# Token-mix weights: loaded in 32x32 squares and turned by VectorE in the last feed-forward chunk, through a DRAM scratch for all tiles

### What does this kernel compute?

```python
x = attention(q, k, v)                                  # (2, 768, 512)
x = x + relu(layer_norm(x) @ w_ch1) @ w_ch2             # feed-forward
theta = x @ w_theta
zr, zi = x * cos(theta), x * sin(theta)
y = einsum('ts,bsd->btd', w_tok_r, zr) + einsum('ts,bsd->btd', w_tok_i, zi)
u = x + y
out = u + relu(u @ w_ch)
```

### What was edited?

The loads of a tile are cut into squares: eight transfers of 96 KB (four for each of the two matrices) put each 32x32 square where a turn of squares by VectorE gives the full turn. At steps 33 to 44 of the feed-forward, one half tile (real or imaginary) a step, VectorE turns 128x768 from `tok_raw` to `tok_flat`, ScalarE makes the high half and VectorE the low half in `tokT[0]`, and ScalarE's queue sends the half tile to the scratch. TensorE's turns of the token weights are gone. In the mix all 12 tiles are fetched from the scratch, where before the first 6 were made in place and saved, and the last 6 fetched. The first result of the mix goes into bank 4 instead of bank 2.

```diff
+    tok_flat = at("tok_flat", [P, S], F32, XT + 28672)
+    TOK_FIRST = 2 * FT + 1
+    def tok_step(s):
+        n = s - TOK_FIRST
+        return (n // 2, n % 2) if 0 <= n < 2 * ST else None
+    def y_bank(m):
+        return ps_y[m % 2] if m else banks[4]
...
 # SyncE
             def load_tok(m, slot):
                 if past(m, 2):
-                    sp.wait_ge(tok_turned, 4 * (m - 1))
+                    sp.wait_ge(tok_turned, 2 * (m - 1))
                 for ri, w in enumerate((w_tok_r, w_tok_i)):
-                    sp.dma_start(tok_raw[:, slot, ri], w[bass.ds(m % ST * P, P), :]).then_inc(tok_in[slot], 16)
-            sp.wait_ge(mm1_done, 2 * FT)
-            load_tok(0, 0)
-            load_tok(1, 1)
+                    rows = w[bass.ds(m * P, P), :].rearrange("(ti r) (c sj cc) -> sj r c ti cc", r=SQUARE, sj=P // SQUARE, cc=SQUARE)
+                    for sj in range(P // SQUARE):
+                        sp.dma_start(tok_raw[SQUARE * sj:SQUARE * (sj + 1), slot, ri].rearrange("p (c ti cc) -> p c ti cc", c=ST, cc=SQUARE),
+                                     rows[sj]).then_inc(tok_in[slot], 16)
             for m in range(2 * FT + 2, STEPS):
                 load_w(m, m % 2)
+                if m == 2 * FT + 2:
+                    sp.wait_ge(mm1_done, 2 * FT)
+                    load_tok(0, 0)
+                if m == 2 * FT + 3:
+                    load_tok(1, 1)
+                if tok_step(m - 2) is not None and tok_step(m - 2)[1] and tok_step(m - 2)[0] + 2 < ST:
+                    load_tok(tok_step(m - 2)[0] + 2, tok_step(m - 2)[0] % 2)
+            def fetch_tok(m, slot):
+                if m == 0:
+                    for ri in range(2):
+                        sp.wait_ge(tok_saved[ri], 16 * ST)
+                if m == 1:
+                    sp.wait_ge(mm1_done, STEPS)
+                    sp.wait_ge(mm2_done, STEPS - 2)
+                if m >= 2:
+                    sp.wait_ge(y_done, m - 1)
+                sp.dma_start(tokT[slot][:, :, :, :].bitcast(F32).rearrange("p a c n -> p (a c n)"), tok_split[m % ST]).then_inc(tok_back[slot], 16)
...
 # ScalarE, in step s: relu_high(s), save_tok of step s-1, w_high(s+2), z_high or trig, tok_high of step s
+            def tok_high(m, ri):
+                act.wait_ge(tok_turned, 2 * m + ri + 1)
+                if past(m, 1):
+                    act.wait_ge(tok_saved[ri], 16 * m)
+                c = ST * ri
+                act.activation(tokT[0][:, 0, c:c + ST], tok_flat[:, :].rearrange("p (c n) -> p c n", c=ST),
+                               ACT.Copy).then_inc(tok_hi, 1)
+            def save_tok(m, ri):
+                act.wait_ge(tok_lo, 2 * m + ri + 1)
+                act.dma_start(tok_split[m].rearrange("p (a c n) -> p a c n", a=2, c=2 * ST)[:, :, ST * ri:ST * (ri + 1)],
+                              tokT[0][:, :, ST * ri:ST * (ri + 1)].bitcast(F32)).then_inc(tok_saved[ri], 16)
...
 # TensorE: tok_turn is gone from the last feed-forward step and from mix_step
-            def tok_turn(m, slot, ri):
-                ...
-                for g in range(2):
-                    turn(tok_bank(m, ri, g), lambda k: tok_raw[:, slot, ri, (3 * g + k) * P:(3 * g + k + 1) * P],
-                         3).then_inc(tok_turned, 1)
             def mix_tokens(m, slot, half):
-                if m < ST:
-                    pe.wait_ge(tok_lo, 4 * m + 2 * half + 2)
-                elif half == 0:
-                    pe.wait_ge(tok_back[slot], 16 * ((m - ST) // 2 + 1))
                 if half == 0:
+                    pe.wait_ge(tok_back[slot], 16 * (m // 2 + 1))
...
                     if m == 0:
                         pe.wait_ge(zs_lo, 2 * ST)
-                        pe.wait_ge(x2_done, TT - CT + 1)
+                        pe.wait_ge(h_lo, STEPS - 1)
...
 # VectorE, in step s: (angles), tok_turn, hidden_low(s), tok_low
+            def tok_turn(m, ri):
+                if ri == 0:
+                    dve.wait_ge(tok_in[m % 2], 128 * (m // 2 + 1))
+                if m or ri:
+                    dve.wait_ge(tok_lo, 2 * m + ri)
+                dve.transpose(tok_flat[:, :], tok_raw[:, m % 2, ri]).then_inc(tok_turned, 1)
+            def tok_low(m, ri):
+                dve.wait_ge(tok_hi, 2 * m + ri + 1)
+                c = ST * ri
+                dve.tensor_tensor(tokT[0][:, 1, c:c + ST], tok_flat[:, :].rearrange("p (c n) -> p c n", c=ST),
+                                  tokT[0][:, 0, c:c + ST].bitcast(F32), ALU.subtract).then_inc(tok_lo, 1)
```

More of the change, by code:

```diff
@@ L276, in turn_banks @@
         return banks[6][:, 0:2 * P], banks[7][:, 0:2 * P]
-    def tok_bank(m, ri, g):
-        return banks[g] if m else banks[4] if g == 0 else banks[6 - ri]
+    def tok_step(s):
[3 more added lines that the diff above has]
+        return ps_y[m % 2] if m else banks[4]
     def uT_of(m):
@@ L405, in load_tok @@
                 if past(m, 2):
-                    sp.wait_ge(tok_turned, 4 * (m - 1))
+                    sp.wait_ge(tok_turned, 2 * (m - 1))
                 for ri, w in enumerate((w_tok_r, w_tok_i)):
-                    sp.dma_start(tok_raw[:, slot, ri], w[bass.ds(m % ST * P, P), :]).then_inc(tok_in[slot], 16)
-            sp.wait_ge(mm1_done, 2 * FT)
-            load_tok(0, 0)
-            load_tok(1, 1)
+                    rows = w[bass.ds(m * P, P), :].rearrange("(ti r) (c sj cc) -> sj r c ti cc", r=SQUARE, sj=P // SQUARE, cc=SQUARE)
+                    for sj in range(P // SQUARE):
+                        sp.dma_start(tok_raw[SQUARE * sj:SQUARE * (sj + 1), slot, ri].rearrange("p (c ti cc) -> p c ti cc", c=ST, cc=SQUARE),
+                                     rows[sj]).then_inc(tok_in[slot], 16)
             for m in range(2 * FT + 2, STEPS):
                 load_w(m, m % 2)
+                if m == 2 * FT + 2:
[15 more added lines that the diff above has]
+                sp.dma_start(tokT[slot][:, :, :, :].bitcast(F32).rearrange("p a c n -> p (a c n)"), tok_split[m % ST]).then_inc(tok_back[slot], 16)
+            fetch_tok(0, 0)
             sp.wait_ge(w_hi, STEPS)
@@ L417, in _ @@
             sp.dma_start(ch_raw[:, :, :], ch_v).then_inc(ch_in, 16)
[L419 to L434, removed]
+            for m in range(1, TT):
                 fetch_tok(m, m % 2)
@@ L741, in _ @@
                 relu_high(s)
+                if tok_step(s - 1) is not None:
+                    save_tok(*tok_step(s - 1))
                 if s + 2 < STEPS:
@@ L747, in _ @@
                     trig(i - CT)
[L749 to L755, removed]
-                for g in range(2):
[L757 to L761, removed]
+                if tok_step(s) is not None:
+                    tok_high(*tok_step(s))
             def uT_high(m):
@@ L781, in mix_step @@
                     x2T_high(TT - LATE + j)
-                if j + 1 < ST:
-                    tok_high(j + 1, (j + 1) % 2, 0)
                 if j >= 1:
@@ L788, in mix_step @@
                     zs_high(1)
-                if j + 1 < ST:
-                    tok_high(j + 1, (j + 1) % 2, 1)
                 if j < LATE:
                     trig(TT - LATE + j)
-            tok_high(0, 0, 0)
-            tok_high(0, 0, 1)
             act.wait_ge(ch_in, 16)
@@ L974, in x2_turn @@
                 pe.wait_ge(xT_lo, ln_before)
-                if t == TT - CT:
-                    pe.wait_ge(tok_lo, 2)
                 if past(t, 1):
@@ L1095, in _ @@
                 project(s - 1, 0)
-                if s == STEPS - 1:
-                    tok_turn(0, 0, 0)
                 project(s - 1, 1)
@@ L1104, in _ @@
             project(STEPS - 1, 1)
-            tok_turn(0, 0, 1)
             def mix_tokens(m, slot, half):
-                if m < ST:
-                    pe.wait_ge(tok_lo, 4 * m + 2 * half + 2)
-                elif half == 0:
-                    pe.wait_ge(tok_back[slot], 16 * ((m - ST) // 2 + 1))
                 if half == 0:
+                    pe.wait_ge(tok_back[slot], 16 * (m // 2 + 1))
                     if m >= 2:
@@ L1123, in mix_tokens @@
                         pe.wait_ge(zs_lo, 2 * ST + c + 1)
-                    mm = three(ps_y[slot][:, :], lambda a: tokT[slot][:, a, c], lambda b: zs[:, b, c],
+                    mm = three(y_bank(m)[:, :], lambda a: tokT[slot][:, a, c], lambda b: zs[:, b, c],
                                c == 0, c == 2 * ST - 1)
@@ L1163, in mix_step @@
                     x2_turn(TT - LATE + j, TT)
-                if j + 1 < ST:
-                    tok_turn(j + 1, (j + 1) % 2, 0)
                 if 1 <= j < TT:
@@ L1171, in mix_step @@
                     theta(TT - LATE + j)
-                if j + 1 < ST:
-                    tok_turn(j + 1, (j + 1) % 2, 1)
                 if 1 <= j < TT:
@@ L1426, in _ @@
                     reduce_angle(i - CT)
+                if tok_step(s) is not None:
+                    tok_turn(*tok_step(s))
                 hidden_low(s)
+                if tok_step(s) is not None:
```

(9 more changed lines are left out.)

### Where does the old version spend its time?

How to read it: one execution, slowest core, us unless ns; L and a number is a source line. 1 busy time by engine, 2 the same in 40 slices (tenths; PEclk the granted TensorE clock), 3 DMA queues, 4 the chain that set the end, 5 groups by cost and what they waited for, 6 DMA issues and landing times.

```text
span 535.0 us, 9219 instructions
## 1 busy us (share of the span) xinstructions
PE 523.8 (98%) x3600; PEld 429.4 (80%) x3600; DVE 215.2 (40%) x586; ACT 200.7 (38%) x406; POOL 210.5 (39%) x186
## 2 busy tenths in 40 slices
PE   7998999999999999999999999999999999999998
PEld 7676877777778788888878888888888887888886
DVE  4788643354431451524243131324454433721112
ACT  2767545444534263435252433332332331400000
POOL 3125735434438555647465937441311120000000
PEclk9999999999999999999999999999999999999999
DMA  9979989322143223132163222220444435535511
GB/s 182 169 182 200 182 180 198 102 80 80 40 158 118 80 79 99 59 119 61 58 196 119 79 80 86 72 87 32 176 178 176 178 137 217 216 138 180 199 53 40
DMA packets 93491, 67.76 MB, mean 127 GB/s; under 512 B 57288, under 2 KB 82120, under 8 KB 91720
## 3 DMA queue, kind: packets, MB, share of 16 engines
q1 hardware_dynamic: 91474, 64.26, 42.0%
q0 software_dynamic: 800, 2.62, 1.3%
q10 hardware_dynamic: 1174, 0.29, 0.4%
HBM read 54.13 MB, written 12.58 MB: 125 GB/s over the span
## 4 chain that ended last, share of the span: by engine, by line
PE 90%; DVE 4%; SPq 2%; DMA 2%; POOL 1%; issue 1%; ACT 1%; DVEq 0%; POOLq 0%
PE bank L808 78%; PE bank L814 4%; PE bank L882 3%; PE bank L918 3%; PE bank L897 2%; DVE x L1386 1%; SPq L337 1%; DMA out<-y_out 1%; PE bank L845 1%; DMA vwin<-in_v 1%; POOL vwin L502 1%; SPq L304 0%; DVE hs L1392 0%; DVE low L1246 0%; PE bank L828 0%
## 5 line engine op out<-in xcount | busy, mean ns | idle before, releaser
L808 PE MATMUL bank<-w2s,hs 128*128 128x512 f32 x576 | 144.8, 397 | 0.5 <-DVE hs L1392 0.5
L808 PE MATMUL bank<-xT,w1s 128*128 128x512 f32 (+1 forms) x588 | 139.9, 384 | 0.0
L808 PEld LDWEIGHTS bank<-w2s,hs 128*128 128x128 f32 x576 | 105.5, 188 | 22.8 <-DVE hs L1392 1.0
L808 PEld LDWEIGHTS bank<-xT,w1s 128*128 128x128 f32 x588 | 106.3, 188 | 20.7 <-DVE xT L1320 0.2
L522 POOL TENSOR_TENSOR w1s<-w_raw,w1s 128x512 fp32r<-128x512 f32 x47 | 61.4, 1307 | 131.0 <-ACT w2s L654 130.7
L808 PE MATMUL bank<-zs,tokT 128*128 128x512 f32 x432 | 103.5, 393 | 0.3 <-DVE x L1386 0.3
L808 PEld LDWEIGHTS bank<-zs,tokT 128*128 128x128 f32 x432 | 80.1, 188 | 16.7 <-issue 0.5
L1392 DVE SCALAR_TENSOR_TENSOR hs<-bank,hs 128x512 fp32r<-128x512 f32 x48 | 33.1, 690 | 133.1 <-ACT hs L707 133.1
L707 ACT ACTIVATE hs<-bank 128x512 fp32r<-128x512 f32 x48 | 28.6, 597 | 121.9 <-PE bank L808 121.9
L524 POOL TENSOR_TENSOR w2s<-w_raw,w2s 128x512 fp32r<-128x512 f32 x48 | 63.6, 1325 | 0.0
L540 POOL TENSOR_TENSOR zraw<-x,turn_k 128x512 f32<-128x512 f32 x12 | 15.5, 1288 | 60.7 <-ACT turn_k L680 60.7
(11 more groups left out here) (116 smaller groups left out, 532.0 us busy)
## 6 DMA issues: line engine op xcount, KB each, us to landing
w_raw<-in_moe_w_ch SPq DMA_DIRECT2D x96, 256.0 KB, 3.0
tok_split<-tokT SPq DMA_DIRECT2D x6, 1536.0 KB, 5.4
tokT<-tok_split SPq DMA_DIRECT2D x6, 1536.0 KB, 6.5
vwin<-in_v SPq DMA_DIRECT2D x15, 176.0 KB
out<-y_out POOLq DMA_DIRECT2D x10, 256.0 KB, 3.5
tok_raw<-in_moe_w_tok_r SPq DMA_DIRECT2D x6, 384.0 KB, 3.1
tok_raw<-in_moe_w_tok_i SPq DMA_DIRECT2D x6, 384.0 KB, 3.8
qk_nat<-in_k SPq DMA_DIRECT2D x10, 192.0 KB, 3.6
```

The source lines that it names most:

```text
L808: mm = pe.matmul(dst, lhs(a), rhs(b), start=first and i == 0, stop=last and i == 2)
```

### How fast was the old version?

| | |
|---|---|
| time, median of 3 runs | 539.4 us (537.4 to 539.56) |
| profiled execution | 536.74 us, span 535.0 us |
| PE busy | 523.8 us (98%) |
| PEld busy | 429.4 us (80%) |
| DVE busy | 215.2 us (40%) |
| ACT busy | 200.7 us (38%) |
| POOL busy | 210.5 us (39%) |
| granted TensorE clock | 1.00 |
| DMA packets | 93491, of them 57288 under 512 B |
| chain that ended last | PE 90%, DVE 4%, SP's queue 2%, DMA 2% |

### Did it help?

The edit cost 1.8% of the run time.

The changed kernel took 548.06 us (median of 4 runs, 546.29 to 549.57) against 538.4 us of the kernel before in the same runs: a ratio of 1.018, 95% interval 1.013 to 1.023. It is slower by 1.8%. The profiled execution took 546.29 us, with a span of 544.5 us.

What follows compares the result with a forecast made beforehand. The prediction took TensorE, busy 98% of the span at full granted clock, to set the end. From 539.4 us it took 9.0 for removed turns and added 1.0 for queue delay: 531.2 us predicted, range 528.5 to 537.

Steps and rivals of the forecast that it cites:

- What TensorE is spared: Token-weight turns leaving TensorE, mostly in the mix: twelve groups of six removed, saving 9.0 us, all on the path.
- VectorE and ScalarE have room: Added work in feed-forward steps: VectorE's turn 1.3 us, low half 1.1 us, no wait expected; ScalarE stays under its step.
- The squares in the queue: Ahead of the next feed-forward weights: a tile's eight squares take about 5 us to send; 1 us allowed.
- The way to the other side: Squares delay feed-forward weights; TensorE waits 3 us in four steps, 12 us, ending at 542 us; slower by over 0.5%: 0.06.
- The fetches: In the mix: fetches of 1.5 MB take 6.5 us and have over 10 us in every step.

### Why was the prediction wrong?

The forecast was 531.2 us with a range of 528.5 to 537 (its sum, 539.4 - 9.0 + 1.0, gives 531.4); the kernel took 548.06 us, 1.8% slower than before.

The main cause: in the feed-forward's third chunk SyncE's queue sent eight 32x32-square transfers ahead of the next feed-forward weights, and only after waiting for VectorE's turn. That closed a ring (turn, eight sendings, weights' landing, ScalarE's splits, VectorE's low halves, next turn) whose four rounds took 17.2, 16.8, 19.9 and 16.7 us where TensorE needs 12.5 us for the same two steps. With the squares sent one weight load later, and nothing else changed, the kernel took 528.06 us, 1.8% faster than before.

- **What TensorE is spared.** Forecast: twelve groups of turns, 9.0 us. Right: 7.8 us in the mix and 1.7 us ahead of it and at its start, 9.4 us in all. With the squares sent one weight load later the span was 526.4 us against 535.0 us before, and the time 0.982 of before.
- **VectorE and ScalarE have room.** Forecast: the turn takes 1.3 us, the low half 1.1 us, no wait. The turn took 0.97 us, the low half 0.96 to 2.07 us. The conclusion held for the work itself: with the whole of it kept, and the loads made two transfers of 384 KB a tile, TensorE did not wait from 280 to 370 us and the kernel took 528.3 us. What the forecast missed is that this work is a link between the queue's waits.
- **The squares in the queue.** Forecast: about 5 us to send, ahead of the next weights, "which eats most, not all, of that slack", 1 us allowed. This is the step that failed. The term sized as 1 us measured 18.4 us: TensorE waited 12.3 us and worked 6 us longer at a lower clock. Sending took 5.5 us for the first two tiles and 6.4 to 7.4 us for the four that are sent after a wait for a turn, not 5; and the sending was set against one step's slack, where it is a link of a ring. Once late, the weights delay ScalarE's token half, that delays the next turn, and that the next squares, so the lateness does not fall back to zero between tiles. With the same 768 KB a tile in the same place, two transfers of whole rows gave 528.3 us and eight gave 541.6 us. To see it, one had to add the durations round the loop and compare them with two steps of TensorE, not to compare each piece with the slack beside it.
- **The way to the other side.** The prediction named it as 3 us of waiting for each of four loads, 12 us in all, and gave a slower kernel 6 chances in 100. The waits came to 12.3 us, in three places of 4.33, 2.25 and 5.69 us. That the sum is so near is luck: each transfer was to cost one wait of its own, but what was lost is the lateness of a ring, 16.1 us by the last wait. Left out was also the clock: in the stretches after the waits the granted clock was 0.6, 0.5 and 0.5 (0.5 is the lower level, 1.2 GHz, against 2.4 GHz), and the next twelve products took 4.62, 4.47 and 5.24 us in place of 2.88 us. After the first two waits this only filled time that TensorE would have waited for the ring; after the last it cost 2.4 us.
- **The fetches.** Forecast: 1.5 MB in 6.5 us, no wait in any tile of the mix. Right: 6.6 us to land, and in the whole mix TensorE waited 0.2 us, for VectorE and not for a fetch.

TensorE after the second and the third wait, in the changed kernel:

```profile
334.76 4.47 PE L817 MATMUL bank<-xT,w1s 128*128 128x512 f32 x12 [2.25 <-POOL w2s L534]
...
353.56 5.24 PE L817 MATMUL bank<-th,x2T 128*128 128x512 f32 x12 [5.69 <-DVE x2T L1309]
358.64 2.65 PE L817 MATMUL bank<-xT,w1s 128*128 128x512 f32 x11
```

Stretches after the three waits, in the same kernel (start and end us, length, busy us and count of PE, PEld, DVE, ACT and POOL, granted clock, DMA share, GB/s):

```profile
316.90:319.00 2.10, 2.01 (x6) 1.56 (x7) 1.59 (x4) 1.89 (x3) 1.34 (x2) 0.63 0.73 271
...
334.70:337.00 2.30, 2.24 (x5) 1.82 (x6) 2.27 (x2) 0.44 (x1) 2.30 (x3) 0.50 0.00 0
...
353.50:356.00 2.50, 2.44 (x6) 1.96 (x7) 1.99 (x4) 1.88 (x3) 1.75 (x2) 0.50 0.79 289
356.00:358.60 2.60, 2.60 (x8) 2.03 (x7) 0.88 (x1) 0.00 (x0) 2.01 (x2) 0.54 0.75 228
358.60:361.00 2.40, 2.40 (x12) 1.97 (x11) 2.06 (x4) 0.00 (x0) 0.00 (x0) 1.00 0.72 224
```

The granted clock is 0.50 and 0.54 for the 5 us after the wait of 5.69 us, and 1.00 after them. TensorE needed 5.08 us from 353.56 to 358.64 for twelve products that take 2.72 us from start to start at 1.00, so 2.4 us of the loss are the clock's alone.

The Trainium skill, page "DMA: Bandwidth & Descriptors", section "Issuing engines are not separate DMA queues", says of the sequencer's time to start a DMA that it "is usually small relative to the DMA itself". For one square the trace agrees, with 0.66 us to send against 2.8 us to land (medians). For eight in a row this case differs: landings overlap and sendings do not, so eight cost 5.5 to 7.4 us of the queue, more than the landing of any one, and the measurement decides.

### What carries over to other kernels?

A queue that waits for a consumer and carries something that the same consumer's stream waits for is a ring: add the durations once round it, sendings included, and compare with the pace of the busiest engine. Send what is needed next first, and behind it the bulk whose deadline is far; here one change of place, which also left the queue hardly anything to wait for, turned 548.06 us into 528.06 us. Price a load cut into many transfers by the sending time of each. Price such a ring by the sum of its rounds over TensorE's pace, less the lead that TensorE's supplies had, and add the slow clock only behind the last wait: here four rounds were 20.6 us over, 16.1 us of it reached TensorE, and about 2.4 us of clock came on top.

### What did the runs show of the hardware?

Sending time does not follow the bytes: it was 0.42 us for 96 KB in 3 KB pieces and 0.66 us for 96 KB in 128 B pieces, but 0.33 and 0.43 us for 384 KB in 3 KB pieces in the kernel before (medians), with single ones up to 2.1 us.

The granted clock fell after some waits and not after others. After waits of 1.70 and 1.71 us, with a tile sent as eight transfers of whole rows, it was 1.00; after waits of 2.25, 4.33 and 5.69 us in the changed kernel it was 0.50, 0.63 and 0.50, and after one of 5.96 us with the eight transfers of whole rows 0.50.

GpSimd and VectorE slowed each other. GpSimd's 128x512 subtraction of two operands in SBUF took 1.28 us (median) in the third chunk of the kernel before and 2.0 us (median) with the squares sent one weight load later; VectorE's 128x768 subtraction, also of two operands in SBUF, took 0.96 to 2.1 us beside GpSimd's work. In the changed kernel the one that started first kept its time in two clear pairs: VectorE's subtraction from 365.90 us took 0.96 us and GpSimd's 128x512 multiplication from 365.91 us took 2.10 us; another such multiplication from 334.67 us took 1.27 us and VectorE's subtraction from 334.70 us took 2.07 us. The Trainium skill, page "SBUF — State Buffer", section "Who interferes with whom", says that a VectorE instruction with two SBUF inputs contends with a GpSimd instruction that reads SBUF; by that rule, the trace agrees. With the squares sent one weight load later both had these durations and the kernel still took 528.06 us, so there the pair was off the path; in the changed kernel VectorE's low half is a link of the ring, and the 2.07 us lie in its longest round.
